# Attention over hashed buckets, soft MoE and tanh FFN: the first four attention units in the order head 0, head 0, head 1, head 1, with scores and probabilities kept by the unit's parity

**Profile.** One profiled execution on the slowest core, in us unless ns is written; L12 is line 12 of the kernel. 1 busy time (PEld: TensorE's weight loads), 2 busy tenths in 40 slices (PEclk: granted clock), 3 DMA queues, 4 the chain that ended last, 5 costly groups with the idle time before them and its releaser, 6 DMA issues.

```text
span 456.4 us, 9725 instructions
## 1 busy us (share of the span) xinstructions
PE 443.9 (97%) x3491; PEld 356.4 (78%) x3491; DVE 341.9 (75%) x780; ACT 353.0 (77%) x677; POOL 162.2 (36%) x230
## 2 busy tenths in 40 slices
PE   8999999999999999999999999889999999999996
PEld 7788888898888888988988534355788888888885
DVE  4777677767867776777776576379999899979991
ACT  7787888878878888788776154188999999999961
POOL 4242551633515525245000010025455455535530
PEclk9999999999999999999999999989999999999999
DMA  8228329175283471842954999930000200020002
GB/s 310 74 56 307 101 46 348 38 231 182 47 316 83 120 274 40 278 141 48 394 226 162 378 422 421 419 157 0 2 0 1 93 1 2 0 93 0 1 1 92
DMA packets 23743, 67.37 MB, mean 148 GB/s; under 512 B 2704, under 2 KB 11792, under 8 KB 18576
## 3 DMA queue, kind: packets, MB, share of 16 engines
q1 hardware_dynamic: 23472, 66.60, 41.1%
q10 hardware_dynamic: 224, 0.16, 0.1%
HBM read 58.09 MB, written 3.15 MB: 134 GB/s over the span
## 4 chain that ended last, share of the span: by engine, by line
PE 91%; DMA 4%; DVE 2%; ACT 1%; issue 1%; SPq 0%; POOL 0%; DVEq 0%; ACTq 0%; POOLq 0%
PE b L1010 15%; PE b L995 14%; PE b L1200 10%; PE b L1201 10%; PE b L1202 10%; PE b L982 9%; PE b L983 7%; DMA ring_b<-in_w 4%; PE b L1118 3%; PE b L965 3%; PE b L1187 2%; PE b L1028 2%; PE b L1052 1%; PE b L1032 1%; PE b L1226 1%
## 5 line engine op out<-in xcount | busy, mean ns | idle before, releaser
L753 DVE TENSOR_REDUCE st<-b 128x1 f32<-128x768 f32 x96 | 91.4, 952 | 57.9 <-PE b L983 57.9
L465 POOL TENSOR_TENSOR uu<-uu,sq 128x256 f32<-128x256 f32 x94 | 70.8, 776 | 103.2 <-ACT uu L602 103.2
L508 ACT ACTIVATE probs<-b,st 128x768 f32<-128x768 f32 x96 | 95.0, 989 | 11.1 <-DVE st L756 7.9
L519 ACT ACTIVATE pt<-b 128x512 f32<-128x512 f32 x96 | 56.9, 592 | 36.2 <-PE b L995 36.2
L995 PE MATMUL b<-const,probs 128*128 128x128 f32 x576 | 78.8, 273 | 0.0
L1200 PE MATMUL b<-woh,gh 128*128 128x512 f32 x192 | 76.0, 396 | 0.0
L1201 PE MATMUL b<-wol,gh 128*128 128x512 f32 x192 | 75.2, 392 | 0.0
L982 PE MATMUL b<-kt,qt 96*128 96x384 f32 x192 | 74.1, 386 | 0.8 <-ACT probs L508 0.5
L995 PEld LDWEIGHTS b<-const,probs 128*128 128x128 f32 x576 | 66.6, 141 | 5.5 <-DVE pt L765 0.3
L426 POOL TENSOR_TENSOR kt<-raw,kt 64x256 fp32r<-64x256 f32 x48 | 33.8, 728 | 99.2 <-ACT kt L478 99.2
L983 PE MATMUL b<-kt,qt 128*128 128x384 f32 x192 | 65.3, 340 | 0.0
(11 more groups left out here) (132 smaller groups left out, 780.1 us busy)
## 6 DMA issues: line engine op xcount, KB each, us to landing
ring<-in_w SPq DMA_DIRECT2D x16, 1024.0 KB, 9.2
ring_b<-in_w SPq DMA_DIRECT2D x9, 1024.0 KB, 8.1
raw<-in_k SPq DMA_DIRECT2D x16, 384.0 KB, 4.3
raw<-in_q SPq DMA_DIRECT2D x16, 384.0 KB, 4.3
ring_n<-in_w SPq DMA_DIRECT2D x4, 1024.0 KB, 11.4
wo_raw<-in_w_out SPq DMA_DIRECT2D x4, 1024.0 KB, 9.6
win<-in_w_in SPq DMA_DIRECT2D x4, 1024.0 KB, 12.1
ring_x<-in_w SPq DMA_DIRECT2D x3, 1024.0 KB, 9.7
```

The source lines that it names most:

```text
L465: ins = pool.tensor_tensor(uu[:, r, cols], uu[:, r, cols], sq[:, r, cols], ALU.mult)
L508: act.activation(probs[:, h].rearrange("p (a n) -> p a n", a=2), score[h][:, :].rearrange("p (a n) -> p a n", a=2)[:, :, 0:HALF], ACT.Exp, ...
L519: act.activation(pt[:, n % 2, h, 0:PT_A], turned(u)[:, 0:PT_A], ACT.Copy).then_inc(pt_a, 1)
L753: dve.tensor_reduce(neg, score[h][:, :].rearrange("p (a n) -> p a n", a=2)[:, :, 0:HALF], AX.XY, ALU.max, negate=True).then_inc(max_done, 1)
```

**Starting point.**

| | before |
|---|---|
| time, median of 3 runs | 458.27 us |
| the three runs | 462.55, 458.27, 457.21 us |
| profiled execution, from its first to its last instruction | 456.4 us |
| PE busy | 443.9 us, 97% |
| ACT busy | 353.0 us, 77% |
| DVE busy | 341.9 us, 75% |
| POOL busy | 162.2 us, 36% |
| chain that ended last, PE's share | 91% |
| mean granted TensorE clock | 0.995 of full speed |

**Task.**

```
q_bits = einsum(q, proj) > 0                       # 6 bits per token; k_bits alike
mask   = q_bucket[:, :, :, None] == k_bucket[:, :, None, :]
scores = where(mask, q @ k.T / sqrt(64), -1e9)     # q, k, v: batch 2, heads 8, 768 tokens, 64 wide
attn   = softmax(scores)
x      = (attn @ v), tokens 1536 x 512
logits = x @ phi                                   # 512 x 32 slots
d      = softmax(logits, over tokens); slots = d.T @ x
slot_out[e] = relu(slots[e] @ w1[e]) @ w2[e]       # 8 experts, 4 slots each, hidden 1024
y      = softmax(logits, over slots) @ slot_out
h      = y @ w_in                                  # 512 x 2048
out    = (h - tanh(h)) @ w_out                     # 2048 x 512
```

**Change tried.** The first four units now run as head 0 tile 0, head 0 tile 1, head 1 tile 0, head 1 tile 1; from unit 4 on the order is as before. What was indexed by head for scores, probabilities and row statistics is now indexed by the unit's parity b. `tile(u)` gives the output tile of a unit. The first tile is complete only after unit 2, so its weigh moves one step later (from step 3 to step 4), and its copy, turn and store with it (TensorE: turn_output from 4 to 5, ScalarE: copy_ot from 4 to 5, VectorE: keep_output from 5 to 6, denominators from 2 to 3). In steps 1 and 2 TensorE turns the probabilities ahead of the next scores. On VectorE both row maxima of the first two units and the masks of head 1 come ahead of the low part of head 1's queries. Five of the matmuls on zeros are gone.

```diff
@@ -239,7 +239,14 @@
         def unit(u):
 
             p, r = divmod(u, UNITS)
+            if u < 4:
+                return p, r // 2, r % 2
             return p, r % 2, r // 2
+
+        def tile(u):
+
+            p, _, t = unit(u)
+            return p * TILES + t
 
         def bits_step(w):
 
@@ -249,6 +256,10 @@
             return None
 
         STEPS = CHUNKS * FT
+
+        def weighed_at(n):
+
+            return 2 * n + 3 if n else 4
 
         def turned(u):
 
@@ -498,21 +509,23 @@
 
             def exp_unit(u):
                 _, h, _ = unit(u)
-                n = u // 2
+                n, b = tile(u), u % 2
                 act.wait_ge(bias_ready, u + 1)
+                if u == 1:
+                    act.wait_ge(masks_in[1], 64)
                 if u >= 2:
                     act.wait_ge(pt_written, 2 * u - 2)
                 if u >= 4:
                     act.wait_ge(den_done, n - 1)
                 total = 8 + 2 * (n % 2) + h
-                act.activation(probs[:, h].rearrange("p (a n) -> p a n", a=2),
-                               score[h][:, :].rearrange("p (a n) -> p a n", a=2)[:, :, 0:HALF], ACT.Exp,
-                               bias=st[:, 5 + 2 * h:6 + 2 * h], scale=st[:, 4 + 2 * h:5 + 2 * h],
+                act.activation(probs[:, b].rearrange("p (a n) -> p a n", a=2),
+                               score[b][:, :].rearrange("p (a n) -> p a n", a=2)[:, :, 0:HALF], ACT.Exp,
+                               bias=st[:, 5 + 2 * b:6 + 2 * b], scale=st[:, 4 + 2 * b:5 + 2 * b],
                                accum_out=st[:, total:total + 1]).then_inc(exp_done, 1)
 
             def copy_pt(u):
                 _, h, _ = unit(u)
-                n = u // 2
+                n = tile(u)
                 if n >= 2:
                     act.wait_ge(pv_done, n - 1)
                 act.wait_ge(pt_written, 2 * u + 1)
@@ -543,8 +556,9 @@
             for w in range(UNIT_ALL + 4):
                 if w < UNIT_ALL:
                     exp_unit(w)
-                if w % 2 == 0 and w >= 4:
-                    copy_ot((w - 4) // 2)
+                for n in range(OUT_ALL):
+                    if w == weighed_at(n) + 1:
+                        copy_ot(n)
                 if 1 <= w <= UNIT_ALL:
                     copy_pt(w - 1)
                 prepare(w)
@@ -695,7 +709,7 @@
 
             def denominators(n):
 
-                dve.wait_ge(exp_done, 2 * n + 2)
+                dve.wait_ge(exp_done, 2 * n + 2 if n else 3)
                 if n == OUT_ALL - 1:
                     dve.wait_ge(rinv_done, n)
                 total = 8 + 2 * (n % 2)
@@ -747,35 +761,37 @@
 
             def row_max(u):
 
-                _, h, _ = unit(u)
-                neg = st[:, 2 * h + 1:2 * h + 2]
+                b = u % 2
+                neg = st[:, 2 * b + 1:2 * b + 2]
                 dve.wait_ge(s_ready, u + 1)
-                dve.tensor_reduce(neg, score[h][:, :].rearrange("p (a n) -> p a n", a=2)[:, :, 0:HALF],
+                dve.tensor_reduce(neg, score[b][:, :].rearrange("p (a n) -> p a n", a=2)[:, :, 0:HALF],
                                   AX.XY, ALU.max, negate=True).then_inc(max_done, 1)
                 dve.wait_ge(max_done, u + 1)
-                dve.scalar_tensor_tensor(st[:, 4 + 2 * h:6 + 2 * h], neg.to_broadcast([P, 2]), NONE,
-                                         st[:, 2 * h:2 * h + 2], ALU.is_lt, ALU.mult).then_inc(bias_ready, 1)
+                dve.scalar_tensor_tensor(st[:, 4 + 2 * b:6 + 2 * b], neg.to_broadcast([P, 2]), NONE,
+                                         st[:, 2 * b:2 * b + 2], ALU.is_lt, ALU.mult).then_inc(bias_ready, 1)
 
             def copy_pt(u):
                 _, h, _ = unit(u)
-                n = u // 2
+                n = tile(u)
                 if n >= 2:
                     dve.wait_ge(pv_done, n - 1)
                 dve.wait_ge(pt_written, 2 * u + 2)
                 dve.tensor_copy(pt[:, n % 2, h, PT_A:S], turned(u)[:, PT_A:S]).then_inc(pt_b, 1)
 
             def step(w):
-                if w % 2 and w >= 5:
-                    keep_output((w - 5) // 2)
-                if w + 1 < UNIT_ALL:
+                for n in range(OUT_ALL):
+                    if w == weighed_at(n) + 2:
+                        keep_output(n)
+                if 1 < w + 1 < UNIT_ALL:
                     row_max(w + 1)
                 if 1 <= w <= UNIT_ALL:
                     copy_pt(w - 1)
                 if w % 2 and bits_step(w):
                     stage_bits(*bits_step(w))
-                if w % 2 == 0 and 2 <= w <= UNIT_ALL:
-                    denominators((w - 2) // 2)
-                    inverses((w - 2) // 2)
+                for n in range(OUT_ALL):
+                    if w == (2 * n + 2 if n else 3):
+                        denominators(n)
+                        inverses(n)
 
             def first_masks(h):
 
@@ -785,12 +801,15 @@
                 ins.then_inc(masks_in[h], 32)
 
             dve.wait_ge(c_const, 16)
-            for h in range(2):
-                stage_bits(0, h)
-                first_masks(h)
-                low_q(h)
+            stage_bits(0, 0)
+            first_masks(0)
+            low_q(0)
+            stage_bits(0, 1)
             dve.wait_ge(ones_set, 1)
             row_max(0)
+            first_masks(1)
+            row_max(1)
+            low_q(1)
 
             for w in range(UNIT_ALL + 4):
                 step(w)
@@ -968,7 +987,7 @@
 
             def scores(u):
                 p, h, t = unit(u)
-                par = p % 2
+                par, b = p % 2, u % 2
                 if u >= 2:
                     pe.wait_ge(exp_done, u - 1)
                 if t == 0:
@@ -977,14 +996,14 @@
                     pe.wait_ge(qa_copied[h], 16 * (p + 1))
                     pe.wait_ge(masks_in[h], 64 * (p + 1))
                 for a in range(2):
-                    dst = score[h][:, a * 512:a * 512 + HALF]
+                    dst = score[b][:, a * 512:a * 512 + HALF]
                     cols = slice(a * HALF, (a + 1) * HALF)
                     pe.matmul(dst, qt[par][0:96, t, FIRST, h, :], key(par, FIRST, h, slice(0, 96), cols), start=True, stop=False)
                     ins = pe.matmul(dst, qt[par][:, t, SECOND, h, :], key(par, SECOND, h, cols=cols), start=False, stop=True)
                 ins.then_inc(s_ready, 1)
 
             def turn_probs(u):
-                _, h, _ = unit(u)
+                b = u % 2
                 pe.wait_ge(exp_done, u + 1)
                 for a, tiles in enumerate((range(4), range(4, TILES))):
                     if 0 < u < UNIT_ALL - 2:
@@ -992,15 +1011,15 @@
                     elif u == UNIT_ALL - 1:
                         pe.wait_ge((pt_a, pt_b)[a], u - 1)
                     for t in tiles:
-                        ins = pe.transpose(turned(u)[:, t * P:(t + 1) * P], probs[:, h, t * P:(t + 1) * P], ident[:, :])
+                        ins = pe.transpose(turned(u)[:, t * P:(t + 1) * P], probs[:, b, t * P:(t + 1) * P], ident[:, :])
                     ins.then_inc(pt_written, 1)
 
             def weigh(n):
 
                 p, t = divmod(n, TILES)
                 par = p % 2
-                pe.wait_ge(pt_a, 2 * n + 2)
-                pe.wait_ge(pt_b, 2 * n + 2)
+                pe.wait_ge(pt_a, 2 * n + 2 if n else 3)
+                pe.wait_ge(pt_b, 2 * n + 2 if n else 3)
                 if n:
                     pe.wait_ge(ot_copied, n)
                 if t == 0:
@@ -1034,17 +1053,20 @@
             bits_before = [2 + sum(1 for w in range(2 * n + 4) if bits_step(w)) for n in range(OUT_ALL)]
 
             def step(w):
+                if w in (1, 2):
+                    turn_probs(w - 1)
                 if 2 <= w + 1 < UNIT_ALL:
                     scores(w + 1)
-                if 1 <= w <= UNIT_ALL:
+                if 3 <= w <= UNIT_ALL:
                     turn_probs(w - 1)
-                if w % 2:
-                    if bits_step(w):
-                        take_bits(*bits_step(w))
-                    if 3 <= w < UNIT_ALL + 3:
-                        weigh((w - 3) // 2)
-                elif w >= 4:
-                    turn_output((w - 4) // 2)
+                if bits_step(w):
+                    take_bits(*bits_step(w))
+                for n in range(OUT_ALL):
+                    if w == weighed_at(n) + 1:
+                        turn_output(n)
+                for n in range(OUT_ALL):
+                    if w == weighed_at(n):
+                        weigh(n)
 
             def warm_up(n):
 
@@ -1058,9 +1080,8 @@
             warm_up(9)
             take_bits(0, 1)
             scores(0)
+            scores(1)
             warm_up(9)
-            scores(1)
-            warm_up(5)
             pe.wait_ge(c_const, 16)
             for w in range(UNIT_ALL + 4):
                 step(w)
```

**Outcome.** The kernel now needs 0.77% more time.

The kernel after took 461.83 us (median of 5 runs, 460.56 to 464.05), the kernel before 458.27 us beside it (5 runs, 457.21 to 462.55): a ratio of 1.0077 with a 95% interval of 1.0051 to 1.0104, so 3.5 us slower. The forecast was 459.8 us. The profiled execution of the kernel after took 464.05 us, the slowest of its five, over a span of 462.3 us.

The account below looks back on a forecast made before the run. TensorE, dense from about 20 us, was taken to keep any delay to the end. The sum was taken at tile 1's weighing in step 5, not by adding both waits: 1.5 us more, 459.8 us, range 457.6 to 462.4.

Parts of the forecast that it names:

- the first wait at the start: Unit 1's turn waits for VectorE's copy behind unit 2's maximum, holding up unit 3's scores: 1.6 us lost, some 0.65 back.
- a fall of the clock at the start: New TensorE gaps between 11.6 and 15 us could lower the granted clock, adding up to 2 us; sets the upper end.
- The chain through VectorE: At the start: first exponential some 2 us earlier; head 1's low part from 11.38 to about 13.8; unit 2's scores no earlier.
- Unit 3's scores: Behind unit 1's turn, they go from 16.02 to about 17.6: 1.6 us lost, of which some 0.65 us comes back.
- The second wait: Step 5: first output's copy, behind unit 5's exponential, ends at about 26.0; tile 1's weighing starts at 26.3, not 24.81.
- The first term: The 1.6 us lost at unit 3's scores behind unit 1's turn, with some 0.65 us coming back.
- the premise that a delay is kept as it is: From about 20 us TensorE has almost no idle time, so a delay getting into that stretch is kept to the end.

Follow-up runs that it names:

- second trace of the changed kernel: The kernel after, unedited, traced and timed a second time against the kernel before: 461.76 us, ratio 1.0093 (1.0060 to 1.0125).
- a variant of the kernel before: The kernel before with TensorE's turn ahead of the scores and VectorE's copy ahead of the maximum in steps 1 and 2: 458.97 us, ratio 1.0028.

**Why the prediction was right or wrong.**

The forecast was 459.8 us in a range of 457.6 to 462.4, a small loss; the kernel took 461.83 us, 3.5 us more than the 458.27 us of the kernel before. The direction and the first wait at the start held. The size did not: 1.5 us were forecast and 3.5 measured. That the time still lies in the range is partly luck, as the upper end was set for a fall of the clock at the start that did not come.

**Main cause.** The loss begins with TensorE's order in the first steps. The change puts the turns of units 0 and 1 (the transposes of their probabilities) ahead of the next scores, while VectorE's copy that frees the turns' buffer stands behind a row maximum. Unit 1's turn waits for it 1.1 us, and unit 3's scores, which stand behind that turn, start only when it is done; so unit 3's maximum and the copy behind it are late too, and unit 2's turn waits 0.9 us. This order alone, put on the kernel before, gave a ratio of 1.0051 (1.0032 to 1.0071) and 1.8 us more up to the first matmuls with phi; with VectorE's copy also moved ahead of the maximum those 1.8 us were gone and the ratio was 1.0028 (1.0013 to 1.0043). In the changed kernel, the scores put ahead of the turns again gave 1.0027 (1.0008 to 1.0046) instead of 1.0077 and 1.0093 in its two comparisons: 2.3 of the 3.5 us came back, and the interval lies clear of both of theirs. Up to the first matmuls with phi it cost the changed kernel 0.9 us. The other 2.6 us of its loss appear later, in the last pair of heads and behind the attention, and what ties them to the change was not settled. Taking the waits away is not enough by itself: with VectorE's copy moved ahead of the maximum in the changed kernel both waits were gone, and the stretch up to the first matmuls with phi was within 0.2 us of the kernel before, but the ratio was still 1.0053 (1.0033 to 1.0073).

**The chain through VectorE.** The prediction had the low part of head 1's queries go behind two maxima, the first exponential start some 2 us earlier, and unit 2's scores start no earlier for it. In the second trace of the changed kernel the exponential starts at 11.55 us, against 13.43 us before, as forecast. Unit 2's scores came 0.5 us earlier, which was not: they start 5.13 us after the first scores, against 5.62 us before, and the low part runs at 13.27 us where 13.8 was forecast. The masks of head 1 took 0.71 us there and 1.52 us in the trace of before, where GpSimd was busy beside them.

**Unit 3's scores.** Forecast 1.6 us later, behind unit 1's turn, of which 0.65 us was to come back. The wait was there, with its length 1.11 us; against the first scores they start 0.87 us later (7.85 against 6.98 us). The term was oversized, mostly because the low part came 0.5 us earlier than the sum had it.

**The second wait, the step that failed.** The prediction had TensorE wait a second time, for ScalarE's copy of the first output, and took its sum of 1.5 us there. There was no idle time there: the copy ended at 25.51 us, and TensorE, itself late, turned the output at 25.63. Instead unit 2's turn waited 0.86 us for VectorE's copy, the same trap a second time. The first term was too large and this wait was missing, and the two errors partly offset each other. Tile 1's weighing, where the sum was taken, was forecast 1.5 us late and came 1.0 us late (25.83 against 24.81 us).

**What the sum left out.** It ended at the weighing of tile 1, on the premise that a delay is kept as it is. Matching instructions of the trace of before and of the second trace of the changed kernel, whose spans differ by 3.7 us, gives the whole account:

- first scores, 9.04 to 9.18 us: +0.14;
- to the first matmuls with phi, 33.12 to 34.14 us: +0.88, the order of the start;
- to the last matmul with phi, 252.14 to 253.46 us: +0.30, which came in the last pair of heads. It is in all six traces with the new order of units, and in none of the four with the old one; putting the five matmuls on zeros back left it there. Not explained;
- to the matmuls that wait for the last expert weights, 292.90 to 295.17 us: +0.95. The weights landed 17.5 us after their issue in both traces of the changed kernel, and 16.45 to 16.74 us in the other eight. In this trace the DMA queue moved 350 GB/s between 256 and 260 us, where it moved 426 GB/s in the trace of before; the first trace of the changed kernel has 416 GB/s in the matching stretch (258 to 262 us) and the same late landing, so that dip is not the reason for both;
- to the matmuls at 303.22 and 307.99 us: +2.50. The granted clock was 0.79, 0.50 and 0.86 of full in the three stretches of 4 us from 292 to 304 us, so TensorE worked at its lower level from the wait for weights on;
- to the end: -1.07. The trace of before had its own fall of the clock there (0.82 and 0.75 between 302 and 310 us), and this one had none.

The fall of the clock is not the whole of it either, as the mean granted clock on record for each execution shows. In three executions of the changed kernel it was 0.998 or more, and they took 460.46 to 460.84 us; 39 executions of the kernel before with such a clock took 456.86 to 461.35 us, with a median of 458.23. So some 2.3 us of the loss are there where the clock hardly fell. Below 0.994 it was in 4 of 11 executions of the changed kernel and in 1 of 64 of the kernel before. (A late higher clock at the start does not show in this mean.)

A plain delay did not do this: the kernel before with 0.95 us of extra work on VectorE had the first phi matmuls 1.04 us later and took 1.0013 (0.9988 to 1.0037) of its time, with its weights landing in 16.45 us and its clock full. Nor does the new order of units have to: with the scores ahead of the turns it took 1.0027. So the premise was not contradicted for a delay as such, and the late landing and the fall of the clock in the wait are something that this program met in both of its traces. All 11 timed runs of it took over 460 us, and 4 of 69 of the kernel before. Whether the place of its instructions, its DMA traffic or the phase of the clock does it is open.

**The clock at the start.** The prediction allowed up to 2 us for a fall in TensorE's new gaps between 11.6 and 15 us. No such fall came: in both traces of the changed kernel the second matmul of each score pair takes 0.33 or 0.34 us from the first scores to 33 us, as in the trace of before. The clock did cost time, but 280 us later. The Trainium skill, page TensorE: Matmul & The Clock Gate, section HAM oscillation, describes a TensorE that falls back to its lower clock while it waits for a transfer, so that the next matmuls start slow. This trace agrees: the eight matmuls behind the wait took 1.93 us instead of 1.06. The wait alone did not decide it: TensorE waited 1.42 us for the last weights in the trace of before as well, and its clock stayed full there.

**What to carry to other kernels.**

When two in-order engines hand work to each other, moving one instruction forward on one engine needs a look at where its releaser stands on the other: TensorE's turn went ahead of the scores, VectorE's copy stayed behind the next maximum, and the turn stood still with the scores behind it. Move both or neither; here neither was best, as with both moved the waits for the copy were gone but the kernels still took 1.0028 and 1.0053 of the time before. A small loss at the start should also be priced at the next place where TensorE waits for memory, as the clock fell in such a wait in both traces of the changed kernel; and a difference of half a per cent needs more than one trace, since the clock falls elsewhere in each.

**What the runs showed of the hardware.**

The higher clock did not come at the same time in executions with the same start. The same 18 matmuls on zeros took 2.27 us in the second trace of the changed kernel and 3.85 us in the first, and the first scores started at 9.18 and at 11.48 us. Three of ten traces, one of them of a variant of the kernel before, had such a late start. The page TensorE: Matmul & The Clock Gate of the Trainium skill, section What's actually happening, says that the point of the change varies from run to run, by about 500 ns. That it varies agrees; the 2.3 us between these two starts are more, and here the measurement decides.

The two head-1 mask instructions on VectorE took 1.52 us together while GpSimd was at work from 8.91 to 11.13 us, and 0.71 us when they started after it had ended.
